# Attention outputs as 64-row products in the two row halves of TensorE, one per token of a pair

### What does this kernel compute?

```python
def _attn_ref(q, k, v, g_norm):                      # (4, 8, 576, 64) each
    kv = np.einsum('bhsd,bhse->bhde', k, v)
    out = np.einsum('bhsd,bhde->bhse', q, kv)
    rms = np.sqrt(np.mean(out * out, axis=-1, keepdims=True) + 1e-06)
    return (out / rms * g_norm)
...
# x = the outputs as (2304, 512); then a dense mixture of 4 experts over all tokens,
x = _moe_ref(x=x, **moe_kwargs)
# then a mixture of 8 experts, one per token, chosen by cosine similarity
return _moe2_ref(x=x, **moe2_kwargs)
```

### Which lines change?

The block-diagonal matrix becomes two 128x64 tiles, each with a k-v matrix in either half of the partitions: tile 0 as it stands in PSUM (head 0 above head 1), tile 1 with the halves swapped. Each output product of 128 rows and 128 columns becomes two of 64 rows and 64 columns, one per token of the pair, in the upper and the lower 64 rows of the array, that write two PSUM banks. ScalarE makes all three copies of the k-v matrices; VectorE's two copies go, and so does the clearing of the tile by GpSimd. The columns of the normalised rows are ordered by token first, and the transposes take them in that order.

```diff
-    kvb = at("kv_blocks", [P, 2, 2, P], F32, o2 + 4608)
+    kvb = at("kv_blocks", [P, 2, 2, DH], F32, o2 + 4608)
...
-            g.memset(kvb[:, :, :, :], 0.0).then_inc(consts_made, 1)
...
                 A(qT[:, s, :, :], qT_banks, ACT.Copy).then_inc(in_copied, 1)
-                for h in range(2):
-                    hp = slice(h * DH, (h + 1) * DH)
-                    A(kvb[hp, s, h, hp], psf[hp, KV0:KV0 + DH], ACT.Copy).then_inc(in_copied, 1)
+                A(kvb[:, s, 0, :], psf[:, KV0:KV0 + DH], ACT.Copy).then_inc(kv_copied, 1)
+                for t in range(2):
+                    A(kvb[t * DH:(t + 1) * DH, s, 1, :], psf[(1 - t) * DH:(2 - t) * DH, KV0:KV0 + DH], ACT.Copy).then_inc(kv_copied, 1)
...
-            def copy_kv(u, s):
-
-                dve.wait_ge(in_copied, 3 * u + 3)
-                if u == 0:
-                    dve.wait_ge(consts_made, 1)
-                for h in range(2):
-                    hp, other = slice(h * DH, (h + 1) * DH), slice((1 - h) * DH, (2 - h) * DH)
-                    V.tensor_copy(kvb[other, s, h, other], psf[hp, KV0:KV0 + DH]).then_inc(kv_copied, 1)
...
-                V.tensor_tensor(yn[:, s, :].rearrange("p (h d) -> p h d", d=DH), out_bank[s].rearrange("p (h d) -> p h d", d=DH),
-                                hsum[:, 2, :].unsqueeze(2).to_broadcast([NP_, 4 * QG, DH]), ALU.mult).then_inc(o_scaled, 1)
+                V.tensor_tensor(yn[:, s, :].rearrange("p (t a d) -> p t a d", t=2, d=DH), out_banks[s].rearrange("p t (a d) -> p t a d", d=DH),
+                                hsum[:, 2, :].rearrange("p (t a) -> p t a", t=2).unsqueeze(3).to_broadcast([NP_, 2, 2 * QG, DH]), ALU.mult).then_inc(o_scaled, 1)
...
                 for j in range(QG):
                     for h in range(2):
-                        to = out_bank[s][:, j * 2 * P:(j + 1) * 2 * P].rearrange("p (t h d) -> p t h d", t=2, h=2)[:, :, h, :]
-                        last = mm(to, qT[:, s, h, j * NP_:(j + 1) * NP_], kvb[:, s, h, :].rearrange("m (t d) -> m t d", t=2), start=True, stop=True)
+                        for t in range(2):
+                            tp, n = slice(t * DH, (t + 1) * DH), (2 * j + h) * DH
+                            last = mm(out_banks[s][:, t, n:n + DH], qT[tp, s, h, j * NP_:(j + 1) * NP_], kvb[tp, s, (t + h) % 2, :], start=True, stop=True)
                 last.then_inc(o_done, 1)
...
                 for j in range(2 * QG):
-                    last = tr(psf[:, 6 * 512 + j * P:6 * 512 + j * P + NP_], yn[:, s, j * P:(j + 1) * P], ident[0:NP_, 0:NP_])
+                    m = (j % 2 * QG + j // 2) * P
+                    last = tr(psf[:, 6 * 512 + j * P:6 * 512 + j * P + NP_], yn[:, s, m:m + P], ident[0:NP_, 0:NP_])
```

More of the change, by code:

```diff
@@ L278, in build @@
         qT_banks = psf[:, 0:1024].rearrange("m (h n) -> m h n", h=2)[:, :, 0:QH]
-        out_bank = [psf[0:NP_, (2 + 2 * s) * 512:(2 + 2 * s) * 512 + QW] for s in range(2)]
+        HW = QW // 2
+        out_banks = [psf[0:NP_, (2 + 2 * s) * 512:(4 + 2 * s) * 512].rearrange("p (t n) -> p t n", t=2)[:, :, 0:HW] for s in range(2)]
         xT_bank = psf[:, 6 * 512:6 * 512 + QW].rearrange("m (g t p) -> m g p t", t=2, p=P)[:, :, 0:NP_, :]
@@ L361, in fill_rows @@
             def fill_rows():
-                sp.wait_ge(consts_made, 9)
+                sp.wait_ge(consts_made, 8)
                 sp.dma_start(rows[0:E2 * CAP].rearrange("(e n) c -> e n c", e=E2)[:, 0:P, :].rearrange("e p c -> p e c"),
@@ L500, in _ @@
             g = nc.gpsimd
-            g.memset(kvb[:, :, :, :], 0.0).then_inc(consts_made, 1)
             g.memset(ident[:, :], 0.0).then_inc(consts_made, 1)
-            pool.wait_ge(consts_made, 2)
+            pool.wait_ge(consts_made, 1)
             g.affine_select(out=ident[:, :], in_=ident[:, :], compare_op=ALU.not_equal, fill=1.0,
@@ L512, in _ @@
             g.memset(fill[:, :], 0.0).then_inc(consts_made, 1)
-            pool.wait_ge(consts_made, 7)
+            pool.wait_ge(consts_made, 6)
             pool.wait_ge(powers_made, 2)
@@ L718, in _ @@
             act.wait_ge(emb_loaded, 16)
-            act.wait_ge(consts_made, 4)
+            act.wait_ge(consts_made, 3)
             A(esq[:, :], embs[:, :], ACT.Square, accum_out=enn[:, 0:1]).then_inc(en_norm, 1)
@@ L742, in square @@
                 act.wait_ge(o_done, u + 1)
-                A(sq[:, :], out_bank[s], ACT.Square).then_inc(o_squared, 1)
+                A(sq[:, :].rearrange("p (t n) -> p t n", t=2), out_banks[s], ACT.Square).then_inc(o_squared, 1)
             def root(u):
@@ L1027, in constants @@
                 V.memset(two[:, 0:2], 1.0).then_inc(p_step, 1)
-            copy_kv(0, 0)
             dve.wait_ge(enT_done, 1)
@@ L1036, in _ @@
             for u in range(UNITS):
-                if u < UNITS - 1:
-                    copy_kv(u + 1, (u + 1) % 2)
                 if u >= 1:
@@ L1104, in _ @@
             dve.wait_ge(p_step, 7)
-            dve.wait_ge(consts_made, 14)
+            dve.wait_ge(consts_made, 13)
             steps = [0]
@@ L1434, in products_in @@
                 if u:
-                    pe.wait_ge(in_copied, 3 * u)
-                    pe.wait_ge(kv_copied, 2 * u)
+                    pe.wait_ge(in_copied, u)
+                    pe.wait_ge(kv_copied, 3 * u)
                 pe.wait_ge(kv_in[s], n_in)
@@ L1454, in outputs @@
                     pe.wait_ge(o_scaled, u - 1)
-                pe.wait_ge(in_copied, 3 * u + 3)
-                pe.wait_ge(kv_copied, 2 * u + 2)
+                pe.wait_ge(in_copied, u + 1)
+                pe.wait_ge(kv_copied, 3 * u + 3)
                 for j in range(QG):
                     for h in range(2):
-                        to = out_bank[s][:, j * 2 * P:(j + 1) * 2 * P].rearrange("p (t h d) -> p t h d", t=2, h=2)[:, :, h, :]
-                        last = mm(to, qT[:, s, h, j * NP_:(j + 1) * NP_], kvb[:, s, h, :].rearrange("m (t d) -> m t d", t=2), start=True, stop=True)
+                        for t in range(2):
+                            tp, n = slice(t * DH, (t + 1) * DH), (2 * j + h) * DH
+                            last = mm(out_banks[s][:, t, n:n + DH], qT[tp, s, h, j * NP_:(j + 1) * NP_], kvb[tp, s, (t + h) % 2, :], start=True, stop=True)
                 last.then_inc(o_done, 1)
@@ L1470, in transposed @@
                 for j in range(2 * QG):
-                    last = tr(psf[:, 6 * 512 + j * P:6 * 512 + j * P + NP_], yn[:, s, j * P:(j + 1) * P], ident[0:NP_, 0:NP_])
+                    m = (j % 2 * QG + j // 2) * P
+                    last = tr(psf[:, 6 * 512 + j * P:6 * 512 + j * P + NP_], yn[:, s, m:m + P], ident[0:NP_, 0:NP_])
                 last.then_inc(xT_done, 1)
-            pe.wait_ge(consts_made, 3)
+            pe.wait_ge(consts_made, 2)
             fillers(2 * WARM // 3)
@@ L1637, in _ @@
             pe.wait_ge(w1_split, 1)
-            pe.wait_ge(in_copied, 3 * (UNITS - 1) + 1)
+            pe.wait_ge(in_copied, UNITS)
             product(0, 0, 0, True, False)
```

### Where does the old version spend its time?

How to read it: one execution, slowest core, us unless ns; L and a number is a source line. 1 busy time by engine, 2 the same in 40 slices (tenths; PEclk the granted TensorE clock), 3 DMA queues, 4 the chain that set the end, 5 groups by cost and what they waited for, 6 DMA issues and landing times.

```text
span 1089.6 us, 18707 instructions
## 1 busy us (share of the span) xinstructions
PE 1073.2 (98%) x5900; PEld 946.9 (87%) x5901; DVE 816.0 (75%) x1329; ACT 525.4 (48%) x1014; POOL 698.8 (64%) x684
## 2 busy tenths in 40 slices
PE   8999999999999999999999999999999999999997
PEld 7898999899989889888989888899887788888886
DVE  4877888887886688788895778888885566666663
ACT  4783544444444344444534453444433356565653
POOL 2497777799868788789976877777734333333321
PEclk9999999999999999999999999999999999999999
DMA  9954777778742165877852243987739939969991
GB/s 237 251 155 137 268 284 271 261 266 288 267 165 83 58 222 171 306 269 260 280 173 77 77 152 133 307 296 263 278 127 365 289 132 338 354 216 374 380 390 67
DMA packets 104306, 252.98 MB, mean 232 GB/s; under 512 B 9806, under 2 KB 49742, under 8 KB 95787
## 3 DMA queue, kind: packets, MB, share of 16 engines
q1 hardware_dynamic: 97792, 237.54, 64.3%
q0 software_dynamic: 6240, 14.47, 3.9%
q10 hardware_dynamic: 203, 0.05, 0.0%
HBM read 173.09 MB, written 79.98 MB: 232 GB/s over the span
## 4 chain that ended last, share of the span: by engine, by line
PE 88%; DVE 3%; DMA 3%; POOL 2%; SPq 2%; ACT 1%; issue 1%; POOLq 0%; DVEq 0%; ACTq 0%
PE ps L1501 29%; PE ps L1503 28%; PE ps L1502 28%; DMA q<-in_q_dram 2%; SPq L340 1%; POOL x_ops_lo L578 1%; PE ps L1580 1%; SPq L342 1%; DVE hT_lo L1078 1%; PE ps L1605 1%; DVE hT_lo L1071 0%; ACT h_by_quadrants L922 0%; DVE x_rows L1089 0%; DVE hT_lo L1076 0%; DMA dispatched_rows<-x_rows,slots 0%
## 5 line engine op out<-in xcount | busy, mean ns | idle before, releaser
L1501 PE MATMUL ps<-w_hi,hT_hi 128*128 128x512 f32 x576 | 227.1, 394 | 1.1 <-DVE x_rows L1089 0.6
L1501 PE MATMUL ps<-x_ops_hi,w_hi 128*128 128x384 f32 x672 | 225.9, 336 | 0.0
L1503 PE MATMUL ps<-w_hi,hT_lo 128*128 128x512 f32 x576 | 225.3, 391 | 0.0
L1503 PE MATMUL ps<-x_ops_hi,w_lo 128*128 128x384 f32 x672 | 225.1, 335 | 0.0
L1502 PE MATMUL ps<-w_lo,hT_hi 128*128 128x512 f32 x576 | 225.1, 391 | 0.0
L1502 PE MATMUL ps<-x_ops_lo,w_hi 128*128 128x384 f32 x672 | 224.9, 335 | 0.0
L1089 DVE SCALAR_TENSOR_TENSOR x_rows<-ps,dense_probs,x_rows 128x512 f32<-128x512 f32 x270 | 192.7, 740 | 15.5 <-PE ps L1503 15.3
L554 POOL TENSOR_TENSOR w_lo<-w_raw,w_hi 128x512 fp32r<-128x512 f32 x96 | 148.2, 1564 | 12.2 <-ACT w_hi L788 8.0
L795 ACT ACTIVATE product<-ps 128x384 f32<-128x384 f32 x48 | 23.6, 491 | 239.0 <-PE ps L1503 239.0
L1501 PEld LDWEIGHTS ps<-w_hi,hT_hi 128*128 128x128 f32 x576 | 108.2, 188 | 24.0 <-DVE x_rows L1089 2.2
L1501 PEld LDWEIGHTS ps<-x_ops_hi,w_hi 128*128 128x128 f32 x672 | 126.2, 188 | 2.2
(11 more groups left out here) (240 smaller groups left out, 2074.3 us busy)
## 6 DMA issues: line engine op xcount, KB each, us to landing
w_slots<-split_parts SPq DMA_DIRECT2D x66, 1024.0 KB, 13.6
w_raw<-in_moe_w_dram SPq DMA_DIRECT2D x96, 512.0 KB, 3.6
ahead_raw<-in_moe_w_dram SPq DMA_DIRECT2D x64, 512.0 KB, 6.9
split_parts<-ahead_hi SPq DMA_DIRECT2D x64, 512.0 KB, 4.2
split_parts<-ahead_lo SPq DMA_DIRECT2D x64, 512.0 KB, 5.7
row_tile<-dispatched_rows POOLq DMA_DIRECT2D x76, 64.0 KB, 6.0
kv<-in_k_dram SPq DMA_DIRECT2D x16, 288.0 KB, 8.2
kv<-in_v_dram SPq DMA_DIRECT2D x16, 288.0 KB, 8.7
```

The lines of the kernel that those rows point to most:

```text
L1501: mm(out_, ah, bh, start=(first and m == 0), stop=False, skip_group_check=not final or not first)
L1503: last = mm(out_, al, bh, start=False, stop=(final and m == n - 1), skip_group_check=not final or not first)
```

### What were the times without the change?

| | before |
|---|---|
| time, median of 3 (us) | 1090.66 (1090.12 to 1092.29) |
| profiled execution, its own time (us) | 1091.39 |
| its span (us) | 1089.6 |
| TensorE busy | 1073.2 us, 98% |
| VectorE busy | 816.0 us, 75% |
| ScalarE busy | 525.4 us, 48% |
| GpSimd busy | 698.8 us, 64% |
| granted TensorE clock, mean | 0.999 |

### What did the forecast say?

The prediction took transfers, then GpSimd's preparation of weights, to bound the attention stage. Of up to 3 us gained at its end it took 0.5 us off 1090.66, forecasting 1090.2 us, range 1087.6 to 1092.6.

### Did it help?

| | before | after |
|---|---|---|
| time, median (us) | 1092.41 (6 runs, 1090.12 to 1097.63) | 1120.95 (6 runs, 1120.09 to 1122.17) |
| span of the profiled execution (us) | 1089.6 | 1119.0 |
| granted TensorE clock, mean | 0.999 | 0.963 |
| TensorE busy (us) | 1073.2 | 1106.9 |

A forecast was written before the change was run, and what follows sets the result against it.

The forecast's parts named there:

- the clock stays at 2.4 GHz: Attention stage: not written in the prediction, which took its durations from the kernel before and gave a lower clock no term.
- a unit's outputs get shorter by 0.55 us: Attention's output products on TensorE: from 1.49 to 0.94 us a unit if row halves overlap, 8.8 us over 16 units.
- adverse case: Attention outputs: without overlap 24 products take 1.87 us, 0.38 more a unit; some 3 us, 1093.7 us; slower by over 0.2%: 0.15.
- the row halves overlap: Attention's output products: pairs in row halves overlap like 64-column products paired in column halves, 39 ns each.
- the copies cost next to nothing: Copies of k-v matrices in attention: VectorE loses two a unit, ScalarE gets a third of 0.21 us.
- a shorter unit hardly shows in the time: Attention's end: up to 3 us earlier, then waiting for weights GpSimd prepares, later by nothing; 0.5 us taken off.

### Why was the prediction wrong?

**The main cause: TensorE's clock fell to 1.2 GHz in the attention stage and stayed there for 82 us, because the stage, with output products 64 columns wide, doesn't bring it back.** In the changed kernel the granted clock is 0.50 from 19.1 to 101.0 us, with TensorE busy throughout by the records, and a unit of attention takes 5.9 us in place of 3.3. That accounts for the loss: the last output product came 29.5 us later and the last write of the dense result 29.6 us later, beside 28.5 us between the medians (1120.95 and 1092.41 us).

**The step that failed was one that the forecast didn't write down: that the clock stays at 2.4 GHz.** The forecast was 1090.2 us, 0.5 us below before: a unit's outputs get shorter by 0.55 us, and nearly nothing of it reaches the end. Every duration in this sum, and in its adverse case (row halves that don't overlap, 1093.7 us), was taken at the clock of the kernel before, whose page shows full speed in all 40 slices. That line tells that the clock was granted to those products, not that it would be granted to others. The forecast put the cost of a lower clock at nothing, without a reason; it was 28.5 us.

**In the attention stage the fall comes after waits; it isn't peculiar to the change.** In the changed kernel it follows waits of 1.24 and 0.39 us for transfers. With unneeded 128-column products placed ahead of the k-v products of two units, where TensorE would wait, the changed kernel took 1092.7 us in three executions of four, beside 1093.0 of before, at a mean clock of 0.999 to 1.000. With half of the outputs left out of the kernel before, waits of 1.50 and 0.24 us made the clock fall too. Waits of this length don't always do so: the profiled execution of before has 1.64 and 0.47 us of them between 24 and 28 us, at full clock. And a fall doesn't need a wait: with ScalarE making all copies in the kernel before, the clock fell at 836.9 us, after 2.9 us in which TensorE was busy by the records, much of it with products 8 columns wide. What tells these cases apart wasn't found. The runs of before on one chip go from 1090.99 us at a mean clock of 0.999 to 1096.76 at 0.994; by an estimate from that mean, the longest has (1 - 0.994) x 1094.9 us of span / 0.5, about 13 us, at half speed, against 82 us after the change. Where in the span these 13 us lie, no trace shows.

**What decides the time is whether the stage brings the clock back, and in these runs that goes with the columns of the output products.** A wait of 5 to 7 us was put into kernels with three kinds of output products; the fourth row is the changed kernel's own fall, after its shorter waits:

| output products | rows | columns | back at 2.4 GHz |
|---|---|---|---|
| before, wait added | 128 | 128 | 30.4 us, 6 us after the wait ended |
| halves, doubled width, wait added (one execution) | 64 | 128 | 29.2 us, 5 us after |
| full rows, half width, wait added | 128 | 64 | 122.7 us, 99 us after: once dense products run |
| as changed (its own waits) | 64 | 64 | 101.0 us, 82 us after it fell: once dense products run |

The third took 1151.2 us with the added wait and 1098.9 without (on another chip, beside 1093.5 and 1093.0 us of before). So the 64 rows, which were suspected first, aren't what holds the clock low. The length of the wait isn't either: in the kernel of before with half of its outputs left out, whose products are 128 columns wide, the clock fell after waits as short as those of the changed kernel, and was back 6.8 us later. What it is about narrow products that leaves the clock low isn't shown. The Trainium skill's page "TensorE: Matmul & The Clock Gate" says, in "What's actually happening", that the array is throttled by default and that "activity releases the throttle". Here the records show TensorE busy for 81 of 81 us at 1.2 GHz, so work by these records wasn't enough, and the measurement decides.

**That the row halves overlap was right; the saving was over-sized.** The forecast gave 0.55 us a unit (1.49 to 0.94 us), from the 39 ns that an instruction of the k-v products, 64 columns wide, costs. At full clock the 24 instructions of a unit's outputs took 1.24 us, 52 ns each, against 1.48 us before: 0.24 us. From the start of the outputs to that of the transposes it was less, 0.15 us: 1.16 us, with the waits filled, where it had been 1.31. Overlap there is: 24 instructions of 64 columns on all 128 rows took 2.18 us, 91 ns each, and 24 of 64 rows and 128 columns 1.55 us, 65 ns each, against 123 ns for 128 rows. The Trainium skill's page "TensorEngine Tiling (Array Packing)" gives up to 2 times where a dimension is at most 64, in "Theoretical Speedup". The trace agrees with 1.9 times for products 128 columns wide (123 / 65) and shows 1.8 for 64 columns (2.18 / 1.24). Most of this gain went into the narrowness: two narrow instructions would cost 182 ns without overlap and cost 104 with it, where the one wide instruction that they replace cost 123.

**That the copies cost next to nothing was right.** With ScalarE making all copies and the products left alone the kernel took 1094.2 us beside 1093.0, a ratio of 1.0013 with 1 inside its interval.

**That a shorter unit hardly shows in the time fits at full clock, but its reason isn't shown.** The changed kernel with filled waits took what before took (ratio 1.000, 0.9976 to 1.0025), as the forecast had it: TensorE's dense products wait for operands that GpSimd prepares, and GpSimd starts no earlier. The only trace of that kernel is of the execution in which the clock fell, so that GpSimd set the pace in the others is argued only; its two filled stretches also took 3.5 us of TensorE's time.

### What carries over to other kernels?

A duration of TensorE holds only at the clock that it was read at: before a change cuts matmuls into narrower ones in a stage that waits for transfers, count what the stage would take at 1.2 GHz as a case of its own. One added wait is a cheap test: here waits of 5 to 7 us made the clock fall in each of three kernels, and the windows after it show whether the stage's own products bring it back. Where they don't, keep the products wide, or fill the first waits with wide products whose result is thrown away; here 3.5 us of them took the loss of 28 us away, in three executions of four.

### What did the runs show that was not expected?

- A TensorE that was busy by the records stayed at 1.2 GHz for 82 us (64 rows, 64 columns) and, from the end of the added wait, for 99 us (128 rows, 64 columns), and came to 2.4 GHz only 4 to 8 us after the first dense products, of 384 columns.
- TensorE doesn't have to wait for its clock to fall: in one trace it fell after 2.9 us of records without a gap, much of them products 8 columns wide.
- The way back is short where the products are wide: 5 to 6 us after a wait of 6 to 7 us, so the wait and its low clock together cost the kernel before 0.35%.
- A cut that leaves the count of columns as it was, two 128-row products of 64 columns for one of 128, made a unit's outputs take 2.18 us in place of 1.48 at full clock.
